# New instruction orders for the attention stage of an attention and two-layer-pair kernel

**Trace summary.** The page is one execution under the profiler, slowest core; times in us unless marked ns, Lnnn a source line. Parts: engine busy times, 40 slices in busy tenths (PEclk is TensorE's granted clock), DMA queues, the critical chain, the costliest instruction groups (busy, mean ns, idle before and its releaser), DMA issues.

```text
span 1120.0 us, 16913 instructions
## 1 busy us (share of the span) xinstructions
PE 1088.4 (97%) x6522; PEld 1034.8 (92%) x6522; DVE 550.5 (49%) x877; ACT 500.8 (45%) x1029; POOL 248.1 (22%) x274
## 2 busy tenths in 40 slices
PE   5899999999999999999999999999999999999998
PEld 4799999998999999999999999999999999999997
DVE  6788888887766433333333346532332332333222
ACT  4778788888755322332333245422322322222222
POOL 6878788986720000000000000000000000000000
PEclk9999999999999999999999999999999999999999
DMA  4556555554234100000000014200000000000000
GB/s 114 123 137 142 137 146 148 139 121 105 80 111 132 39 1 1 1 1 1 1 1 1 1 57 131 77 1 1 29 1 29 1 11 18 1 29 1 29 1 29
DMA packets 83763, 59.47 MB, mean 53 GB/s; under 512 B 46548, under 2 KB 71396, under 8 KB 83684
## 3 DMA queue, kind: packets, MB, share of 16 engines
q1 hardware_dynamic: 82848, 57.90, 19.7%
q10 hardware_dynamic: 836, 0.49, 0.2%
HBM read 35.88 MB, written 4.79 MB: 36 GB/s over the span
## 4 chain that ended last, share of the span: by engine, by line
PE 84%; DVE 6%; ACT 3%; issue 3%; POOL 2%; DMA 1%; SPq 1%; ACTq 0%; DVEq 0%; POOLq 0%
PE psum L926 36%; PE psum L954 36%; PE psum L637 5%; PE psum L565 3%; PE psum L591 3%; DVE Xlo L788 2%; ACT E L695 1%; PE psum L580 1%; DVE QK L826 1%; DVE negmax L778 1%; DVE Xlo L792 1%; DVE XTlo L796 1%; ACT QK L758 1%; ACT Xhi L714 1%; ACT O L726 1%
## 5 line engine op out<-in xcount | busy, mean ns | idle before, releaser
L926 PE MATMUL psum<-xhi,Whi 128*128 128x384 f32 x768 | 257.7, 336 | 1.3 <-DVE Wlo L285 1.3
L926 PE MATMUL psum<-xhi,Wlo 128*128 128x384 f32 x768 | 257.8, 336 | 0.0
L926 PE MATMUL psum<-xlo,Whi 128*128 128x384 f32 x768 | 257.2, 335 | 0.0
L926 PEld LDWEIGHTS psum<-xhi,Whi 128*128 128x128 f32 x768 | 144.3, 188 | 5.8 <-DVE Wlo L285 1.6
L926 PEld LDWEIGHTS psum<-xlo,Whi 128*128 128x128 f32 x768 | 144.2, 188 | 4.1
L926 PEld LDWEIGHTS psum<-xhi,Wlo 128*128 128x128 f32 x768 | 144.1, 188 | 0.0
L907 DVE SCALAR_TENSOR_TENSOR glo<-act,sb_sb,ghi 128x384 fp32r<-128x384 f32 x96 | 59.5, 619 | 145.6 <-ACT ghi L894 145.6
L894 ACT ACTIVATE ghi<-act,sb_sb 128x384 fp32r<-128x384 f32 x96 | 59.2, 617 | 158.5 <-PE psum L954 150.3
L910 DVE TENSOR_TENSOR glo<-act,ghi 128x384 fp32r<-128x384 f32 x96 | 53.6, 559 | 152.6 <-ACT ghi L896 152.6
L954 PE MATMUL psum<-ghi,Whi 128*128 128x384 f32 x384 | 128.3, 334 | 0.0
L954 PE MATMUL psum<-glo,Whi 128*128 128x384 f32 x384 | 128.3, 334 | 0.0
(11 more groups left out here) (105 smaller groups left out, 1832.2 us busy)
## 6 DMA issues: line engine op xcount, KB each, us to landing
Q<-QK SPq DMA_DIRECT2D x60, 144.0 KB, 2.5
QK<-QK SPq DMA_DIRECT2D x30, 288.0 KB, 3.3
wraw<-in_moe_w_in_dram SPq DMA_DIRECT2D x32, 256.0 KB, 2.9
wraw<-in_moe_w_out_dram SPq DMA_DIRECT2D x32, 256.0 KB, 3.1
vraw<-in_v_dram SPq DMA_DIRECT2D x32, 128.0 KB, 2.9
raw<-in_q_dram SPq DMA_DIRECT2D x30, 128.0 KB, 2.6
raw<-in_k_dram SPq DMA_DIRECT2D x30, 128.0 KB, 2.8
inv_row<-inv_dram SPq DMA_DIRECT2D x16, 144.0 KB, 3.1
```

The source lines that it names most:

```text
L926: mm = pe.matmul(hps(n), w[i][:, kt * P:(kt + 1) * P], x[C % 2][:, kt, :], start=kt == 0 and j == 0, stop=kt == KT - 1 and j == 2)
```

**Timings so far.**

- time, median of 3 (lowest to highest): 1121.18 us (1120.84 to 1121.55)
- profiled execution: time, span: 1121.89 us, 1120.0 us
- PE busy: 1088.4 us, 97%
- DVE, ACT, POOL busy: 550.5, 500.8, 248.1 us
- attention, by its own matrix work: about 11 to 316 us
- PE busy, 120 to 150 us (amid attention): 28.83 of 30 us
- PE busy, 420 to 1120 us: 696.81 of 700 us
- granted clock of PE: 1.00 in every stretch

**Reference program.**

```python
q_rot, k_rot = (rotate(q), rotate(k))
scores = scale * np.matmul(q_rot, k_rot.transpose(0, 1, 3, 2))
scores = scores - np.max(scores, axis=-1, keepdims=True)
attn = np.exp(scores)
attn = attn / (np.sum(attn, axis=-1, keepdims=True) + 1e-09)
attn_out = np.matmul(attn, v)
x = attn_out.transpose(0, 2, 1, 3).reshape(B * S, H * D)
h = x @ moe_w_in                       # 512 -> 2048
x = (s * np.maximum(h, 0.0)**2 + b) @ moe_w_out
h = x @ moe2_w_in
out = (h * (1.0 / (1.0 + np.exp(-1.702 * h)))) @ moe2_w_out
```

**Patch.** Only constants change: the lists of jobs of the five engines for a steady step, the lists of the first steps, and the PSUM slots of the jobs. In the steady step of PE the score jobs after PV0 stand in one run (S01 to S12, then X00, X01, S13), where X jobs and a prep job stood between them; prep and X jobs follow PV1 directly; prep is done for the pair three ahead (two before). On ACT, exp00 now comes after evac0 and nothing but exponentials follows up to exp11. On DVE, klo0 and klo1 are for the pair three ahead. The first steps and the bank order of the later blocks (BANK_ORDER) are set anew to match. Cut to its core (the first lists of ACT, DVE and SP, and most of FIRST_SLOTS, are left out):

```diff
-    PE_ORDER = order("XQ@-1 XT@-1 prep0@2 IT@-1 X10@-1 X11@-1 X12@-1 X13@-1 S00@1 PV0@-1 H@-1 S01@1 prep1@2 S02@1 "
-                     "S03@1 S10@1 X00@0 X01@0 S11@1 ST@1 X02@0 X03@0 S12@1 S13@1 PV1@-1")
-    ACT_ORDER = order("exp10@0 hi01@-1 exp11@0 hi02@-1 expT@0 hi03@-1 exp12@0 exp13@0 xhi@-8 gate@-2 evac1@-2 hiQ@-1 "
-                      "hiT@-1 qk0@2 icp@-1 hi10@-1 hi11@-1 hi12@-1 hi13@-1 exp00@1 evac0@-1 qk1@2 exp01@1 exp02@1 "
-                      "exp03@1 hi00@0")
-    DVE_ORDER = order("gate@-2 sum1@-2 loQ@-1 loT@-1 klo0@2 lo10@-1 lo11@-1 lo12@-1 lo13@-1 max00@1 sum0@-1 max01@1 "
-                      "max02@1 max03@1 klo1@2 max10@1 lo00@0 max11@1 lo01@0 maxT@1 lo02@0 max12@1 max13@1 lo03@0 inv@0")
-    POOL_ORDER = order("eps@-1 finish@-3 rot0@2 rot1@2 xlo@-9 V1@-1 vlo1@-1 V0@0 vlo0@0")
-    SP_ORDER = order("put@-2 kcopy0@1 loadv1@-1 kcopy1@1 loadv0@0 load0@3 get@-2 qcopy0@2 load1@3 qcopy1@2")
-    SLOTS = [0, 1, 2, 1, 7, 6, 0, 1, 1, 2, 0, 3, 1, 2, 0, 3, 2, 3, 2, 0, 1, 3, 1, 2]
-    BANK_ORDER = (2, 3, 7, 6, 0, 1, 4, 5)
-    PE_FIRST = order("prep0@0 prep1@0 S00@0 S01@0 S02@0 S03@0 prep0@1 ST@0 S10@0 X00@0 X01@0 prep1@1 X02@0 XQ@0 X03@0 "
-                     "S11@0 S12@0 S13@0 prep0@2 S00@1 S01@1 S02@1 S03@1 prep1@2 S10@1 S11@1 S12@1 XT@0 S13@1 ST@1 "
-                     "prep0@3 X10@0 X11@0 X12@0 X13@0 X00@1 S00@2 S01@2 PV0@0 prep1@3 ST@2 S02@2 S03@2 S10@2 S11@2 "
-                     "S12@2 X01@1 X02@1 X03@1 X10@1 S13@2 PV1@0 XQ@1 XT@1 IT@0 X11@1 X12@1 X13@1 prep0@4 PV0@1 S00@3 "
-                     "S01@3 S02@3 S03@3 S10@3 X00@2 prep1@4 IT@1 X01@2 S11@3 ST@3 X02@2 X03@2")
     ...
-    POOL_FIRST = order("rot0@1 rot1@1 rot0@2 rot1@2 rot0@3 V0@0 V1@0 vlo0@0 eps@0 rot1@3 V0@1 vlo1@0 vlo0@1 rot0@4 eps@1 "
-                       "rot1@4 V1@1 V0@2 vlo1@1")
+    PE_ORDER = order("XT@-1 X10@-1 X11@-1 IT@-1 X12@-1 X13@-1 S00@1 PV0@-1 H@-1 S01@1 S02@1 S03@1 ST@1 S10@1 S11@1 "
+                     "S12@1 X00@0 X01@0 S13@1 PV1@-1 prep0@3 X02@0 prep1@3 X03@0 XQ@0")
+    ACT_ORDER = order("exp12@0 hi01@-1 exp13@0 gate@-2 evac1@-2 qk0@2 hi02@-1 qk1@2 hi03@-1 hiQ@-1 hiT@-1 icp@-1 "
+                      "hi10@-1 hi11@-1 hi12@-1 hi13@-1 xhi@-8 evac0@-1 exp00@1 exp01@1 exp02@1 exp03@1 expT@1 "
+                      "exp10@1 exp11@1 hi00@0")
+    DVE_ORDER = order("max10@1 max11@1 max12@1 max13@1 lo00@0 lo01@0 gate@-1 sum1@-1 inv@0 klo0@3 lo02@0 "
+                      "klo1@3 lo03@0 loQ@0 loT@0 lo10@0 lo11@0 lo12@0 lo13@0 max00@2 sum0@0 max01@2 max02@2 max03@2 "
+                      "maxT@2")
+    POOL_ORDER = order("rot1@3 eps@0 V0@0 V1@0 vlo0@0 vlo1@0 finish@-1 xlo@-9 rot0@4")
+    SP_ORDER = order("qcopy1@2 kcopy0@2 loadv1@0 load0@4 loadv0@1 kcopy1@2 qcopy0@3 load1@4 put@0 get@0")
+    SLOTS = [1, 0, 5, 7, 1, 4, 3, 1, 2, 0, 1, 3, 0, 2, 1, 7, 6, 0, 2, 1, 7, 2, 1, 6]
+    BANK_ORDER = (6, 0, 7, 1, 2, 3, 4, 5)
+    PE_FIRST = order("prep0@0 prep1@0 S00@0 S01@0 S02@0 prep0@1 S03@0 ST@0 S10@0 prep1@1 X00@0 S11@0 S12@0 S13@0 S00@1 "
+                     "prep0@2 S01@1 S02@1 S03@1 S10@1 prep1@2 S11@1 ST@1 XQ@0 XT@0 X01@0 X02@0 S12@1 S13@1 X03@0 IT@0 "
+                     "X10@0 X11@0 X12@0 X13@0 prep0@3 PV0@0 S00@2 S01@2 S02@2 S03@2 ST@2 prep1@3 S10@2 S11@2 S12@2 "
+                     "S13@2 PV1@0 X00@1 X01@1 XT@1 XQ@1 X02@1 X03@1 prep0@4 prep1@4 X10@1 X11@1 X12@1 X13@1 PV0@1 "
+                     "S00@3 IT@1 S01@3 S02@3 ST@3 S03@3 S10@3 S11@3 X00@2 X01@2 S12@3 S13@3 PV1@1 prep0@5 X02@2")
     ...
+    POOL_FIRST = order("rot0@1 rot1@1 rot0@2 rot1@2 V0@0 eps@0 V1@0 vlo0@0 rot0@3 vlo1@0 rot1@3 eps@1 V0@1 vlo0@1 rot0@4 "
+                       "rot1@4 rot0@5 eps@2 V1@1 V0@2 vlo1@1 vlo0@2 rot1@5 finish@0 V1@2 vlo1@2 rot0@6 finish@1")
     ...
-    FIRST_SLOTS = [0, 0, 0, 3, 2, 1, 0, 3, 2, 0, 3, 3, 0, 1, 6, 1, 0, 3, 2, 0, 3, 1, 0, 3, 1, 2, 0, 3, 1, 2, 0, 3, 2,
     ...
+    FIRST_SLOTS = [0, 0, 0, 1, 3, 0, 2, 1, 3, 0, 5, 0, 3, 1, 2, 0, 1, 3, 1, 0, 3, 2, 1, 1, 3, 4, 5, 0, 3, 2, 0, 1, 4,
     ...
```

More of the change, by code:

```diff
@@ L77, in fused_kernel @@
-    BANK_ORDER = (2, 3, 7, 6, 0, 1, 4, 5)
-    PE_FIRST = order("prep0@0 prep1@0 S00@0 S01@0 S02@0 S03@0 prep0@1 ST@0 S10@0 X00@0 X01@0 prep1@1 X02@0 XQ@0 X03@0 "
[4 rows of a table removed]
-    ACT_FIRST = order("qk0@0 qk1@0 exp00@0 exp01@0 qk0@1 exp02@0 exp03@0 expT@0 hi00@0 qk1@1 hi01@0 hiQ@0 hi02@0 hi03@0 "
[5 rows of a table removed]
-    DVE_FIRST = order("klo0@0 klo1@0 max00@0 max01@0 max02@0 max03@0 klo0@1 maxT@0 max10@0 lo00@0 klo1@1 lo01@0 loQ@0 "
[5 rows of a table removed]
-    POOL_FIRST = order("rot0@1 rot1@1 rot0@2 rot1@2 rot0@3 V0@0 V1@0 vlo0@0 eps@0 rot1@3 V0@1 vlo1@0 vlo0@1 rot0@4 eps@1 "
-                       "rot1@4 V1@1 V0@2 vlo1@1")
@@ L97, in fused_kernel @@
-    SP_FIRST = order("load0@2 qcopy0@1 load1@2 kcopy0@1 qcopy1@1 kcopy1@1 load0@3 load1@3 qcopy0@2 qcopy1@2 kcopy0@2 "
-                     "kcopy1@2 load0@4 loadv0@1 qcopy0@3 qcopy1@3 load1@4 load0@5 kcopy0@3 loadv1@1 loadv0@2 kcopy1@3 "
-                     "put@0 get@0 qcopy0@4 qcopy1@4 load1@5")
-    FIRST_SLOTS = [0, 0, 0, 3, 2, 1, 0, 3, 2, 0, 3, 3, 0, 1, 6, 1, 0, 3, 2, 0, 3, 1, 0, 3, 1, 2, 0, 3, 1, 2, 0, 3, 2,
-                   6, 1, 0, 1, 3, 2, 3, 1, 3, 0, 2, 1, 3, 0, 1, 4, 5, 1, 3, 0, 1, 1, 7, 4, 6, 0, 1, 2, 3, 0, 1, 2, 7,
-                   0, 2, 3, 3, 2, 1, 0]
+    PE_ORDER = order("XT@-1 X10@-1 X11@-1 IT@-1 X12@-1 X13@-1 S00@1 PV0@-1 H@-1 S01@1 S02@1 S03@1 ST@1 S10@1 S11@1 "
+                     "S12@1 X00@0 X01@0 S13@1 PV1@-1 prep0@3 X02@0 prep1@3 X03@0 XQ@0")
@@ new lines, in fused_kernel @@
+    POOL_ORDER = order("rot1@3 eps@0 V0@0 V1@0 vlo0@0 vlo1@0 finish@-1 xlo@-9 rot0@4")
[3 more added lines that the diff above has]
+    PE_FIRST = order("prep0@0 prep1@0 S00@0 S01@0 S02@0 prep0@1 S03@0 ST@0 S10@0 prep1@1 X00@0 S11@0 S12@0 S13@0 S00@1 "
[4 rows of a table added]
+    ACT_FIRST = order("qk0@0 qk1@0 exp00@0 exp01@0 qk0@1 exp02@0 exp03@0 qk1@1 expT@0 hi00@0 exp10@0 exp11@0 exp12@0 "
[5 rows of a table added]
@@ new lines, in fused_kernel @@
+    DVE_FIRST = order("klo0@0 klo1@0 max00@0 max01@0 max02@0 klo0@1 max03@0 maxT@0 max10@0 klo1@1 lo00@0 max11@0 "
[5 rows of a table added]
+    POOL_FIRST = order("rot0@1 rot1@1 rot0@2 rot1@2 V0@0 eps@0 V1@0 vlo0@0 rot0@3 vlo1@0 rot1@3 eps@1 V0@1 vlo0@1 rot0@4 "
+                       "rot1@4 rot0@5 eps@2 V1@1 V0@2 vlo1@1 vlo0@2 rot1@5 finish@0 V1@2 vlo1@2 rot0@6 finish@1")
+    SP_FIRST = order("load0@2 qcopy0@1 load1@2 kcopy0@1 qcopy1@1 kcopy1@1 load0@3 load1@3 qcopy0@2 qcopy1@2 kcopy0@2 "
+                     "loadv0@1 kcopy1@2 load0@4 load1@4 qcopy0@3 qcopy1@3 load0@5 kcopy0@3 put@0 kcopy1@3 loadv1@1 "
+                     "loadv0@2 qcopy0@4 get@0 kcopy0@4 load1@5 load0@6 put@1 loadv1@2 qcopy1@4 loadv0@3 get@1")
@@ L103, in fused_kernel @@
+    FIRST_SLOTS = [0, 0, 0, 1, 3, 0, 2, 1, 3, 0, 5, 0, 3, 1, 2, 0, 1, 3, 1, 0, 3, 2, 1, 1, 3, 4, 5, 0, 3, 2, 0, 1, 4,
+                   5, 7, 1, 0, 1, 2, 0, 3, 1, 0, 3, 2, 1, 0, 3, 0, 3, 2, 7, 2, 3, 0, 2, 6, 7, 2, 3, 0, 1, 7, 2, 0, 3,
+                   1, 0, 2, 7, 6, 1, 0, 2, 1, 0]
     FIRST = -4
```

**Effect.** The edit hardly moved the run time (-0.14%).

The changed kernel takes 1119.24 us (median of 21 runs, 1118.94 to 1122.14); the kernel before takes 1121.08 us beside it (median of 21, 1120.40 to 1121.95). The ratio is 0.9986, 95% interval 0.9980 to 0.9992: faster by 0.14%, 1.6 to 1.8 us.

What follows compares the result with a forecast made beforehand. TensorE was taken as the bound in attention. From 1121.2 us, +0.8 for steady pairs and -2 for first and last steps gave 1120 us, 8 times in 10 between 1115 and 1125.5.

Steps and rivals of the forecast that it cites:

- A steady pair: Attention on TensorE: new stops of 0.7 us per pair replace the old 0.59, 0 to +1.5 us over twelve pairs.
- The rival: Attention: readers 0.3 us later than counted, every pair 0.3 us longer, 1125 us; chance of slower by over 0.2%: 0.27.
- The three stops: TensorE in a steady pair: 0.4 us before ST, 0.1 more before S10, about 0.2 before prep1, together 0.7 us.
- 0.4 us before ST and 0.1 before S10: TensorE after PV0: ST's slot frees at 2.25 us but TensorE arrives at 1.85; S10 waits 0.1 more for an exponential.
- evac0 starts at 0.74: ScalarE, counted from the end of PV0: evac0 starts at 0.74 us and exp00 follows at about 1.3.
- Ahead of prep1: TensorE: prep1 takes PV1's slot one prep job after PV1 ends, before its two readers are done, about 0.2 us.
- The size of a maximum: VectorE in attention: row maxima take 0.72 us each, as do exponentials, so readers fall behind score jobs of 0.6 us.
- The first steps: 1 us less: Start of attention: PV0 of the first pair comes before the scores of the third, taken as 1 us less.
- The last steps: 1 us less: End of attention: no rotations or prep are left to serve, taken as 1 us less.

**Why the prediction was right in the time and wrong in where it came from.**

The main cause of the gain: in the old order GpSimd added eps to the sums of pair 13 (16 pairs of heads, counted from 0) only behind the split of the first weights of the following blocks, which itself waited 6.8 us for scores and then ran for 4.3 us; VectorE stood 3.0 us before the inverse, and TensorE lost 1.6 us. The new order of GpSimd puts the eps job ahead of that split. Moving this one job alone in the old kernel brought the ratio to 0.9985; the whole change has 0.9986. The rest of the change comes to about nothing: the steady pairs got longer by 0.95 us in all, and the end got shorter by another 1.1.

- **A steady pair: 0.7 us of stops against 0.59, 0 to +1.5 us in all.** Sign and size came out, by luck. A pair went from 18.04 to 18.15 us, 0.95 us over the nine pairs measured. But the 0.59 us is the idle time that the trace shows, while the forecast's 0.7 is a distance between starts; counted like that the old stop was 0.7 us, and the new one, 0.6, is no longer. The 0.1 us came from elsewhere: four transposing jobs of the exponentials with that of the inverse take 1.99 us instead of 1.77, the two that transpose rotated q and k 1.17 instead of 1.01, and score jobs next to one another give part of it back. The forecast has none of these terms. The rival, readers 0.3 us later than counted and so 1125 us, didn't come.
- **The three stops that make up the 0.7 us.** The end was right, the terms were not. Behind PV0, the first product with V, TensorE runs three score jobs, then ST (the score job for the last rows of both heads), then S10, the next score job. From the end of PV0 to the start of S10 the forecast comes to 3.5 us (with 1.15 for ST), and 3.49 were measured, but it put 0.4 us before ST and 0.1 before S10. Measured were under 0.1 and about 0.6. The step that failed is "evac0 starts at 0.74" (evac0 is ScalarE's copy of PV0's result, exp00 the exponential behind it whose slot ST takes): it had stood at 0.74 only because an exponential was ahead of it on ScalarE in the old order. In the new one it is first and starts 0.2 us after PV0 ends, exp00 follows at 0.73, and ST gets its slot 0.5 us sooner. S10 waits for the third exponential all the same, as the second must wait for its maximum behind VectorE's copy of PV0's half. With the maximum taken over half a row that wait went, S10 came 0.3 us earlier, and a pair took 17.70 us; the other half of the stop, 0.3 us, stayed. Ahead of prep1, the second transposing job of q and k, 0.2 us were forecast. It was under 0.1: the job before it held TensorE for 0.50 us, and the like job behind it for 0.44.
- **The size of a maximum.** The forecast took 0.72 us. In the traces a maximum over 576 elements lasts 0.75 us and one over 288 from 0.44 to 0.46. "VectorE: DVE Perf Modes" of the Trainium skill, section "The TRN2 errata — SBUF-src ops pay a fixed extra latency per instruction", gives VectorE 120 cycles plus one per element at 0.96 GHz for a PSUM source. By that estimate a maximum costs 0.73 us for 576 elements and 0.43 for 288; the traces agree within 0.03.
- **The first steps: 1 us less.** No gain is shown. From its first job to PV0 of pair 3 TensorE took 88.33 us in the kernel before and 88.03 with the eps job moved, which has the same first steps; it took 87.95 in the changed kernel and 88.74 in the one that differs from it by the earlier weights' split alone. One execution can differ from another by more than the two orders do. But the changed kernel had one prep job (0.5 us) more behind it, and that comes back at the end.
- **The last steps: 1 us less, for want of rotations and prep.** The last three pairs gave 2.67 us. The forecast missed the cause of 1.57 us, the eps job behind the weights' split, though the wait was to be had from the trace before: the inverse waited 3.0 us for GpSimd once, at 277.9 us, and TensorE 0.9 us for the inverse. I had seen TensorE's wait and read it as no part of the change, since I looked at the orders of a steady step and not at what runs between two steps near the end. The other 1.1 us, close to the 1 us forecast, is a balance of several parts that no run takes apart: 0.5 us for the prep job done earlier, 0.9 for the score jobs of pairs 14 and 15 (0.3 of it a stop before S10 of pair 15 that was longer than in a steady pair) and 0.6 for the remaining jobs together, against 0.9 us that TensorE waits longer before PV0 of pairs 14 and 15.

The sum from PE's first job to PV0 of pair 15: 297.11 us before, 295.01 after, 2.1 us less; the medians say 1.84. The forecast of 1120 us was 0.8 us high. It came so close because it took 2 us off for the first and the last steps, where 2.67 came at the end alone, over half of them from a cause that it didn't have.

A 0.21 us job on GpSimd came 4.3 us after the wait for scores had ended, behind two jobs that had nothing to do with it. "PSUM — Partial Sum Buffer" of the Trainium skill, section "Engine vs sequencer instructions", says that the queues of ScalarE, VectorE and GpSimd are strict FIFO, and these rows agree.

**What to carry to other kernels.**

An engine that is 22% busy can still stop the one that is 97% busy, when a short job that others need stands in its list behind a long one that waits for something late. Look at the last step or two of a pipeline by themselves and ask of each wait what stands ahead of its releaser. To compare two orders of the same work, line up one milestone per unit of work, and take the parts before the first unit, between units and behind the last apart: here they had different signs, and the time from launch to the first matrix product added 0.7 us to the difference of two profiles, and it belonged to neither kernel. Don't compare a shown idle time with a distance between starts.

**What the runs showed of the hardware.**

- From the start of an exponential (0.73 us for 576 columns, with the read of its sum behind it) to the first product that takes over its slot there passed 0.97 us in each of three kernels: 122.11 to 123.08 before, 139.93 to 140.90 after, 137.47 to 138.44 with half the maximum. It is a good unit for estimates of slot reuse.
- The idle time that the profile shows before a matrix product understates a stop by 0.1 to 0.2 us (0.40 shown and 0.6 by the starts in the changed kernel, 0.59 and 0.7 in the one before), since the product ahead of it counts as busy until its modelled end.
